# The dense feed-forward's buffers, 192 bytes further on in every SBUF partition

**Profile.** How to read it: one execution, slowest core, us unless ns; L and a number is a source line. 1 busy time by engine, 2 the same in 40 slices (tenths; PEclk the granted TensorE clock), 3 DMA queues, 4 the chain that set the end, 5 groups by cost and what they waited for, 6 DMA issues and landing times.

```text
span 938.0 us, 14848 instructions
## 1 busy us (share of the span) xinstructions
PE 810.5 (86%) x4874; PEld 703.6 (75%) x4874; DVE 624.2 (67%) x1082; ACT 476.3 (51%) x799; POOL 85.4 (9%) x135
## 2 busy tenths in 40 slices
PE   3555405988899997899999899999999999999998
PEld 2333205978798887899999888888888888888886
DVE  5999998989999967667868566444444443443433
ACT  7988856766777724456656533233233233232322
POOL 4000011001000002334432300000000000000000
PEclk9756756999999996899999999999999999999999
DMA  8811115778777775876776430110200300000000
GB/s 248 259 24 19 20 18 155 235 221 240 247 215 242 247 262 189 299 265 228 243 276 217 119 51 1 43 25 1 66 2 0 67 0 0 34 1 1 34 1 34
DMA packets 111553, 113.67 MB, mean 121 GB/s; under 512 B 65904, under 2 KB 83056, under 8 KB 111120
## 3 DMA queue, kind: packets, MB, share of 16 engines
q1 hardware_dynamic: 98736, 89.45, 32.5%
q10 hardware_dynamic: 9312, 12.98, 3.9%
q0 software_dynamic: 3456, 10.62, 3.3%
HBM read 73.56 MB, written 17.69 MB: 97 GB/s over the span
## 4 chain that ended last, share of the span: by engine, by line
PE 59%; DMA 3%; DVE 2%; issue 1%; ACT 0%; SPq 0%; POOL 0%; ACTq 0%; DVEq 0%; POOLq 0%
PE psD L1781 8%; PE psD L1783 8%; PE psD L1782 8%; PE psT L1781 6%; PE psT L1783 6%; PE psT L1782 6%; PE psS L1781 4%; PE psS L1783 4%; PE psS L1782 4%; DMA final<-xs 1%; PE psY L1783 1%; PE psY L1781 1%; PE psY L1782 1%; DMA xl<-final 1%; PE psS L1682 0%
## 5 line engine op out<-in xcount | busy, mean ns | idle before, releaser
L1579 DVE TENSOR_TENSOR r<-rl 128x512 f32<-128x512 f32 x96 | 66.4, 692 | 136.9 <-ACT rl L1073 136.9
L1073 ACT ACTIVATE rl<-psD 128x512 f32<-128x512 f32 x96 | 57.3, 597 | 194.2 <-PE psD L1783 193.3
L1781 PE MATMUL psD<-xlT_hi,wi_hi 128*128 128x512 f32 x288 | 113.6, 394 | 1.6 <-DVE xlT_lo L1281 1.6
L1783 PE MATMUL psD<-xlT_hi,wi_lo 128*128 128x512 f32 x288 | 112.9, 392 | 0.0
L1782 PE MATMUL psD<-xlT_lo,wi_hi 128*128 128x512 f32 x288 | 111.8, 388 | 0.0
L1281 DVE TENSOR_TENSOR h_lo<-r,h_hi 128x512 fp32r<-128x512 f32 x96 | 66.5, 693 | 65.8 <-ACT h_hi L1076 65.8
L1076 ACT CAST h_hi<-r 128x512 fp32r<-128x512 f32 x96 | 59.5, 620 | 73.8 <-DVE r L1579 73.8
L1781 PE MATMUL psT<-h_hi,wo_hi 128*128 128x512 f32 x192 | 75.7, 394 | 0.0
L1783 PE MATMUL psT<-h_hi,wo_lo 128*128 128x512 f32 x192 | 75.3, 392 | 0.0
L1782 PE MATMUL psT<-h_lo,wo_hi 128*128 128x512 f32 x192 | 74.5, 388 | 0.0
L1781 PEld LDWEIGHTS psD<-xlT_hi,wi_hi 128*128 128x128 f32 x288 | 54.2, 188 | 12.5 <-issue 1.8
(11 more groups left out here) (230 smaller groups left out, 2004.2 us busy)
## 6 DMA issues: line engine op xcount, KB each, us to landing
w1r<-in_moe_w SPq DMA_DIRECT2D x9, 1536.0 KB, 7.2
qk<-in_qkh SPq DMA_DIRECT2D x24, 512.0 KB, 4.2
w2r<-in_moe_w SPq DMA_DIRECT2D x8, 1536.0 KB, 8.0
A<-in_decay SPq DMA_DIRECT2D x16, 576.0 KB, 4.8
Kt<-Ku SPq DMA_DIRECT2D x88, 96.0 KB, 2.9
Qt<-Qu SPq DMA_DIRECT2D x88, 96.0 KB, 2.4
vs<-in_vh SPq DMA_DIRECT2D x24, 256.0 KB, 4.8
rows<-xs ACTq DMA_DIRECT2D x24, 192.0 KB, 4.1
```

What stands on the lines that cost most here:

```text
L1073: nc.scalar.activation(rl[:, :], bank[4 + n % 2], ACT.Relu).then_inc(s_rl, 1)
L1579: dve.tensor_tensor(r2[:, n % 2, :], rl[:, :], rl[:, :], ALU.mult).then_inc(s_r2, 1)
L1781: pe.matmul(out, left[0], right[0], start=first, stop=False)
L1783: return pe.matmul(out, left[1], right[0], start=False, stop=last)
```

**Starting point.**

| | us |
|---|---|
| median of 3 runs | 942.48 |
| lowest and highest | 939.44, 943.44 |
| profiled execution, its own time | 939.73 |
| span of its trace | 938.0 |

**Task.**

```python
def _moe2_ref(x, w_in, w_out) -> np.ndarray:
    h = np.maximum(x @ w_in, 0.0)
    return (h * h @ w_out).astype(np.float32)

def reference(**kwargs):
    ...
    x = np.ascontiguousarray(attn_out.transpose(0, 2, 1, 3)).reshape(B * S, H * D)
    x = _moe_ref(x=x, **moe_kwargs)
    return _moe2_ref(x=x, **moe2_kwargs)
```

**Change tried.** One buffer of 48 float32 values per partition, 192 bytes, is allocated at the head of the dense stage's stack. Nothing reads or writes it. `xl`, `xlT`, `rl`, `r2`, `xlt`, `h2` and `ob`, which follow it, begin 192 bytes further on; no instruction, wait or other buffer is changed.

```diff
             five = ExitStack()
             with five:
+                alloc(five, "room", [P, 48])
                 xl = alloc(five, "xl", [P, 2, TS, DM])
                 xlT = [alloc(five, f"xlT_{n}", [P, 2, KC, TK], F32R) for n in ("hi", "lo")]
                 rl = alloc(five, "rl", [P, TK])
```

**After the run.** New time over old: 0.9959, so close to no change.

| | before | after |
|---|---|---|
| median, us | 942.66 (20 runs, 937.24 to 948.13) | 937.94 (20 runs, 934.16 to 943.29) |
| ratio, 95% interval | | 0.9959 (0.994 to 0.9978) |
| span of the profiled execution, us | 938.0 | 937.5 |

The measured ratio gives 0.41% or 3.9 us, with an interval from 2.1 to 5.7 us; the two medians lie 4.7 us apart, which is inside it. The two profiled executions lie only 0.5 us apart, so the difference has to be read in the stage and not in the span.

The account below looks back on a forecast made before the run. The prediction took TensorE to bound the dense stage, with 1728 matmuls making 394 us. Its terms (moving reads at most 3 us, load into xl some tenths of a microsecond) were summed to nothing: 942.0 us, range 938.5 to 945.5 us.

Parts of the forecast that it names:

- what bounds the stage: Dense stage: TensorE busy for all 80 us from 640 to 720 us; VectorE and ScalarE have over 45 us slack.
- the bound on the size: Dense matmuls' moving reads: the place has cost at most about 2 ns each; 1728 x 2 ns is 3 us.
- The sum is nothing: Whole kernel: moving reads, load into xl and last outputs together change nothing, so 942.0 us.
- the mirror image: Dense moving reads: a 2 to 4 ns stall goes away, giving 936 to 939 us; faster by over 0.5%: 0.08.
- Within 0.5%: Whole kernel: the time changes by no more than 0.5% either way, chance 0.83.
- The way to the other side: Dense moving reads: one more 15 ns stall per matmul, 26 us, giving 968 us; slower by over 0.5%: 0.09.
- the transfers stay out of it: Load into xl, 5.0 us at 529.7 us, on the path: may move by some tenths of a microsecond.

**Why the prediction was right about the size and wrong about the sum.**

**The cause.** The change is faster because the rows that stream through TensorE now begin a multiple of 256 bytes away from the weights in SBUF; before it was 64 bytes past such a multiple. The step from one dense matmul to the next goes from 228.9 to 226.7 ns, and 1728 x 2.2 ns is 3.8 us of the measured 3.9 us (ratio 0.9959, interval 0.994 to 0.9978). With the weights alone moved by 64 bytes, to a multiple of 512 from the rows, the kernel took 938.54 us (ratio 0.9947, interval 0.9921 to 0.9973) with the same 226.7 ns. With weights and rows moved together by the 192 bytes it took 943.40 us (0.9994, interval 0.9965 to 1.0023) with the old 228.9 ns.

**Right: what bounds the stage.** The prediction had TensorE as the only engine on the path, with 1728 matmuls of 228 ns in 394 us. The trace after has TensorE busy in all of 80 us with 353 starts in place of 349, and VectorE and ScalarE as before (34.1 and 25.8 us).

**Nearly right: the bound on the size.** The prediction split a step of 228 ns into 213 ns for 512 columns at 2.4 GHz and 15 ns besides. It compared this with the experts' matmuls, 13 ns over their columns, and said that the place had cost at most about 2 ns each, 3 us in all. Measured: 2.2 ns each, 3.8 us, 0.8 us over that bound. The step of 228 ns came from 80 us over a count of 351, which holds two matmuls that had begun earlier; by the starts it is 228.9 ns, 15.6 ns over the columns. And 1728 x 2 ns was 3.5 us, written as 3.

**Wrong: "The sum is nothing".** The step that failed is the reading of those 2 ns. They were taken as an upper bound for something that probably was not there, and the mirror image (a stall of 2 to 4 ns that goes away) was given only 8% for over 0.5%. They were the whole effect. The main cause was thus in the prediction, but on the side that it thought unlikely. The experts' weights and moving rows lie 48 x 512 bytes apart, and those matmuls show the undisturbed gap of 13.3 ns; the dense ones lay 64 bytes off and showed 15.6 ns. What was missing was to work out the distance between the two buffers that TensorE reads at once, in both stages. The forecast looked only at where the moving rows lie. The median of 937.94 us fell 0.6 us below the low end of 938.5 us. Taken as a ratio on the 942.48 us from which the forecast set out, it is 938.6 us, just inside. "Within 0.5%" holds for the middle of the result, while its interval reaches to 0.6% and the two medians are 0.50% apart. That the gain would be small followed from the bound; that it came out on the inner side of 0.5% is luck.

**The way to the other side.** The prediction's slower case was a full 15 ns stall for each matmul, 26 us. It was too large for any place that was tried: the worst distance, 192 bytes past a multiple of 256, has steps of 233.3 ns, 4.4 ns over those of before, or 7.7 us for the stage (950.52 us against 942.84 us, one run each).

**Right: the transfers stay out of it.** The load into `xl` on the path took 5.06 us after and 5.04 us before, and where no transfer ran (566 to 580 us) the steps differed by the same 2.2 ns.

**What hid it.** The profiled execution of after shows 2.7 us lost at the start of the dense stage, where TensorE was granted the lower clock (0.50, that is 1.2 GHz) from 538 to 544 us and started 14 matmuls instead of 26. In the dense stages of the eight profiled executions such a stretch is there in five and absent in three. It appears with steps of 226.7 ns as well as with 228.9 ns, so it is not put down to the address. Why it comes and goes was not settled. At the lower clock the steps are 427 ns at every distance that it met (multiples of 256 bytes and 64, 128 and 192 past them), which is 512 columns at 1.2 GHz and nothing over.

**Beside the Trainium skill.** Its page "TensorE: Matmul & The Clock Gate", section "Step-by-step: what each phase is for", says that "Loading the next tile's weights doesn't steal SBUF read bandwidth from the running matmul". Its page "SBUF — State Buffer", section "Who interferes with whom", which is on engines that share ports, says that TensorE never waits on anyone. That TensorE does not wait on other engines agrees with these traces: after the change its mean step is 226.7 ns while VectorE and ScalarE rest and 226.6 ns while they work. That its own two reads leave each other alone is not borne out: moving the weights alone by 64 bytes changed the step from 228.9 to 226.7 ns. That the loads and the streaming rows meet in SBUF is an inference from this. The runs show that the step depends on the distance of the two addresses; no record shows the stall itself.

**What to carry to other kernels.**

Shown here for float32 products of 512 columns, to be tried elsewhere: where a long stream of matmuls is bound by TensorE, with a new weight load for each, place the stationary and the moving buffers so that their starts differ by a multiple of 256 bytes, and keep it so from one product to the next; here that is 1% of each step against the 64-byte offset and 3% against the worst. Two groups of matmuls whose steps exceed their columns' time by different amounts are a sign to compare the distances of their operands' addresses, and a count of starts per stretch shows an effect that single runs bury in their spread of 9 to 11 us. Take the steps from the start times: the count of a stretch also holds the matmuls that began ahead of it, which here was an error of 1 ns in the step, half of the effect.

**What the runs showed that was not expected.**

- The step between float32 matmuls of 512 columns depends on the distance between weights and moving rows, with a period of 256 bytes: 226.7 ns at 0, 228.9 at 64, 232.4 at 128, 233.3 at 192. The period rests on two pairs (0 and 256, 64 and 320); distances that are no multiple of 64 bytes were not tried.
- Each distance has a rhythm of its own that does not follow the program: steps equal, or repeating every three, seven, or two matmuls.
- The stream has a memory. After a change of distance from 64 to 256 bytes nine to ten matmuls pass before it settles, and alternating the distance every nine matmuls loses more (231.1 ns in the half that should have gained) than leaving it at the worse of the two values.
- The gap over the columns' time is there at the full clock alone: 13.3 ns (226.7 - 213.3) at best for 512 columns and the same 13.3 ns for the experts' 256 (120 ns), but none at the lower clock, where 512 columns take 427 ns whatever the distance.
